# Moving tiles to other SBUF offsets in a two-network kernel with split float32 weights

**Profiler page.** One profiled execution on the slowest core, in us unless ns is written; L12 is line 12 of the kernel. 1 busy time (PEld: TensorE's weight loads), 2 busy tenths in 40 slices (PEclk: granted clock), 3 DMA queues, 4 the chain that ended last, 5 costly groups with the idle time before them and its releaser, 6 DMA issues.

```text
span 1117.4 us, 24067 instructions
## 1 busy us (share of the span) xinstructions
PE 1112.0 (100%) x9732; PEld 1014.9 (91%) x9732; DVE 899.8 (81%) x966; ACT 633.1 (57%) x688; POOL 40.4 (4%) x39
## 2 busy tenths in 40 slices
PE   9999999999999999999999999999999999999998
PEld 8999999999999999999999999999999999999997
DVE  8897888878888787887878878788787887876776
ACT  7765655555555555555555555465555655546544
POOL 5332000000000000000000000000000000000000
PEclk9999999999999999999999999999999999999999
DMA  4310010100101001010010100001000010000000
GB/s 179 108 55 1 1 34 0 33 0 0 33 0 33 0 0 33 0 33 0 0 33 0 33 0 4 29 0 33 0 27 6 0 33 0 10 5 11 6 2 29
DMA packets 10664, 22.48 MB, mean 20 GB/s; under 512 B 1424, under 2 KB 1424, under 8 KB 10640
## 3 DMA queue, kind: packets, MB, share of 16 engines
q1 hardware_dynamic: 10496, 22.12, 6.0%
q10 hardware_dynamic: 144, 0.01, 0.0%
HBM read 15.83 MB, written 6.29 MB: 20 GB/s over the span
## 4 chain that ended last, share of the span: by engine, by line
PE 99%; DMA 0%; ACT 0%; issue 0%; DVE 0%
PE h_ps L753 31%; PE acc_a L767 31%; PE acc_b L775 21%; PE h_ps L760 16%; PE h_ps L788 0%; PE h_ps L929 0%; DMA taps<-tap_w 0%; PE acc_a L929 0%; PE acc_a L848 0%; PE acc_a L822 0%; PE acc_b L830 0%; PE acc_b L842 0%; PE acc_a L823 0%; PE acc_b L824 0%; PE acc_a L829 0%; ACT out_a L477 0%
## 5 line engine op out<-in xcount | busy, mean ns | idle before, releaser
L358 ACT CAST g_hi<-hidden 128x1024 fp32r<-128x1024 f32 x254 | 267.3, 1052 | 351.0 <-DVE hidden L589 238.0
L610 DVE TENSOR_TENSOR g_lo<-hidden,g_hi 128x1024 fp32r<-128x1024 f32 x254 | 310.8, 1224 | 126.5 <-ACT g_hi L358 126.4
L753 PE MATMUL h_ps<-in_hi_a,win_hi_a 64*128 64x512 f32 x1012 | 390.8, 386 | 0.0
L767 PE MATMUL acc_a<-g_hi,wout_hi_a 64*128 64x512 f32 x1012 | 390.8, 386 | 0.0
L767 PE MATMUL acc_a<-g_hi,wout_lo_a 64*128 64x512 f32 x1012 | 390.8, 386 | 0.0
L753 PE MATMUL h_ps<-in_hi_a,win_lo_a 64*128 64x512 f32 x1012 | 390.8, 386 | 0.0
L753 PE MATMUL h_ps<-in_lo_a,win_hi_a 64*128 64x512 f32 x1012 | 390.7, 386 | 0.0
L775 PE MATMUL acc_b<-g_hi,wout_b 64*128 64x512 f32 x1012 | 350.4, 386 | 0.0
L767 PE MATMUL acc_a<-g_lo,wout_hi_a 64*128 64x512 f32 x1012 | 310.1, 386 | 0.0
L775 PE MATMUL acc_b<-g_lo,wout_b 64*128 64x512 f32 x1012 | 310.1, 386 | 0.0
L584 DVE SCALAR_TENSOR_TENSOR hidden<-hidden,h_ps 128x1024 f32<-128x1024 f32 x126 | 153.8, 1221 | 59.9 <-ACT hidden L348 59.7
(11 more groups left out here) (119 smaller groups left out, 1216.7 us busy)
## 6 DMA issues: line engine op xcount, KB each, us to landing
xwin_a<-x_win SPq DMA_DIRECT2D x16, 259.0 KB, 2.7
raw_in<-w_in SPq DMA_DIRECT2D x8, 512.0 KB, 3.7
out_t<-out_a SPq DMA_DIRECT2D x16, 256.0 KB, 2.9
xwin_b<-x_win SPq DMA_DIRECT2D x15, 259.0 KB, 3.0
raw_out<-w_out SPq DMA_DIRECT2D x8, 384.0 KB, 3.6
out_t<-out_b SPq DMA_DIRECT2D x16, 128.0 KB, 2.3
xnext_b<-x_win SPq DMA_DIRECT2D x1, 259.0 KB, 4.2
taps<-tap_w ACTq DMA_DIRECT2D x1, 7.0 KB, 2.7
```

The costliest lines, as they stand in the source:

```text
L358: nc.scalar.copy(g_hi[:, g % PARTS, :], hidden[:, g % 2, :]).then_inc(hi_ready, 1)
L610: nc.vector.tensor_tensor(g_lo[:, g % PARTS, :], hidden[:, g % 2, :], g_hi[:, g % PARTS, :].bitcast(F32), ALU.subtract).then_inc(lo_ready, 1)
L753: return nc.tensor.matmul(bank(g, c), w[HALVES[r], columns(g, c)], x[HALVES[r], :], start=start, stop=c == 0 and r == 1 and term == 2)
L767: return nc.tensor.matmul(acc_a[acc][:, :], w[HALVES[r], g * CPG + c, :], x[HALVES[r], g % PARTS, c * TOK:(c + 1) * TOK], start=g == 0 and ...
```

**Old kernel.**

| what | value |
|---|---|
| time, median of 3 runs | 1119.53 us (1119.46 to 1119.81) |
| span of the profiled execution | 1117.4 us |
| TensorE busy | 1112.0 us, 100% of the span, 9732 matmuls |
| weight loads busy | 1014.9 us, 91% |
| VectorE busy | 899.8 us, 81% |
| ScalarE busy | 633.1 us, 57% |
| TensorE in the chain that ended last | 99% |
| mean granted TensorE clock | 1.000 |

**Reference program.**

```python
# filter: w = softmax(weight) over the 7 taps of each head
out = np.einsum('hk,bskhg->bshg', w, x_unf)

# first network
h = x @ w_in
relu6 = np.clip(h + 3.0, 0.0, 6.0)
g = h * relu6 / 6.0
x = (g @ w_out).astype(np.float32)

# second network, with its own weights
h = x @ w_in
g = np.where(h > 0.0, h, alpha * (np.exp(np.minimum(h, 0.0)) - 1.0))
return (g @ w_out).astype(np.float32)
```

**Change tried.** Only addresses in SBUF change; instructions, operands' sizes, waits and their order stay. The second network's inputs and weights move to 32, 64, 96 and 1536 bytes past a multiple of 2048, and the four parts of `g_hi` and `g_lo`, now separate tiles, move to 128, 256, 512 and 1024 bytes past one. The first network's operands and `hidden` stay on a common distance. `diag`, `out_a` and `out_b` now lie in one scratch tile, `early`, and input tiles of the remaining features take 128 partitions as before.

```diff
@@ -80,39 +80,71 @@
         three = sb("three", [P, 1])
         sb("filler", [P, 320])
 
-        win_hi_a = [sb(f"win_hi_a{m}", [P, FF], F32R) for m in range(2)]
-        win_lo_a = [sb(f"win_lo_a{m}", [P, FF], F32R) for m in range(2)]
-        win_hi_b = [sb(f"win_hi_b{m}", [P, FF], F32R) for m in range(2)]
-        win_lo_b = [sb(f"win_lo_b{m}", [P, FF], F32R) for m in range(2)]
-        wout_hi_a = [sb(f"wout_hi_a{m}", [P, CHUNKS, DA], F32R) for m in range(2)]
-        wout_lo_a = [sb(f"wout_lo_a{m}", [P, CHUNKS, DA], F32R) for m in range(2)]
-        wout_b = [sb(f"wout_b{m}", [P, CHUNKS, 2 * DB], F32R) for m in range(2)]
-
+        def gap(name, words):
+            sb(name, [P, words])
+
+        win_hi_a, win_lo_a, win_hi_b, win_lo_b = [], [], [], []
+        wout_hi_a, wout_lo_a, wout_b = [], [], []
+        in_hi_a, in_lo_a, in_hi_b, in_lo_b = [], [], [], []
+        g_hi, g_lo = [], []
+
+        def weights_in(m):
+            for name, made in (("win_hi_a", win_hi_a), ("win_lo_a", win_lo_a),
+                               ("win_hi_b", win_hi_b), ("win_lo_b", win_lo_b)):
+                made.append(sb(f"{name}{m}", [P, FF], F32R))
+
+        def weights_out(m):
+            wout_hi_a.append(sb(f"wout_hi_a{m}", [P, CHUNKS, DA], F32R))
+            wout_lo_a.append(sb(f"wout_lo_a{m}", [P, CHUNKS, DA], F32R))
+            wout_b.append(sb(f"wout_b{m}", [P, CHUNKS, 2 * DB], F32R))
+
+        def part(n):
+            g_hi.append(sb(f"g_hi{n}", [P, CPG * TOK], F32R))
+            g_lo.append(sb(f"g_lo{n}", [P, CPG * TOK], F32R))
+
+        def inputs(made, name, m):
+            made.append(sb(f"{name}{m}", [P, TOK], F32R))
+
+        weights_in(0)
+        weights_out(0)
+        for made, name in ((in_hi_a, "in_hi_a"), (in_lo_a, "in_lo_a"), (in_hi_b, "in_hi_b"), (in_lo_b, "in_lo_b")):
+            inputs(made, name, 0)
         raw_in = [sb(f"raw_in{s}", [P, 2, CPP * P]) for s in range(STAGES)]
-        raw_out = [sb(f"raw_out{s}", [P, CPP, D]) for s in range(STAGES)]
-
+        hidden = sb("hidden", [P, 2, CPG * TOK])
         conv_a = sb("conv_a", [DA, TOK])
         conv_b = sb("conv_b", [2 * DB, TOK])
-
-
-        in_hi_a = [sb(f"in_hi_a{m}", [DA, TOK], F32R) for m in range(2)]
-        in_lo_a = [sb(f"in_lo_a{m}", [DA, TOK], F32R) for m in range(2)]
-        in_hi_b = [sb(f"in_hi_b{m}", [2 * DB, TOK], F32R) for m in range(2)]
-        in_lo_b = [sb(f"in_lo_b{m}", [2 * DB, TOK], F32R) for m in range(2)]
-
-        hidden = sb("hidden", [P, 2, CPG * TOK])
-        g_hi = sb("g_hi", [P, PARTS, CPG * TOK], F32R)
-        g_lo = sb("g_lo", [P, PARTS, CPG * TOK], F32R)
-
         half_b1 = sb("half_b1", [2 * DB, TOK])
         sum_b1 = sb("sum_b1", [2 * DB, TOK])
         half_b2 = sb("half_b2", [DB, TOK])
-        out_a = sb("out_a", [DA, TOK])
-        out_b = sb("out_b", [DB, TOK])
-        diag = sb("diag", [P, TAPS, P])
-        xnext_b = sb("xnext_b", [2 * DB, WIN])
+        early = sb("early", [P, 1024])
+
+        gap("gap_to_32", 8)
+        inputs(in_hi_a, "in_hi_a", 1)
+        weights_in(1)
+        gap("gap_to_64", 8)
+        inputs(in_lo_a, "in_lo_a", 1)
+        weights_out(1)
+        gap("gap_to_96", 8)
+        inputs(in_lo_b, "in_lo_b", 1)
+        gap("gap_to_128", 8)
+        part(0)
+        gap("gap_to_256", 32)
+        part(1)
+        gap("gap_to_512", 64)
+        part(2)
+        gap("gap_to_1024", 128)
+        part(3)
+        gap("gap_to_1536", 128)
+        inputs(in_hi_b, "in_hi_b", 1)
+
+        raw_out = [sb(f"raw_out{s}", [P, CPP, D]) for s in range(STAGES)]
         xwin_a = sb("xwin_a", [DA, WIN])
         xwin_b = sb("xwin_b", [2 * DB, WIN])
+        xnext_b = sb("xnext_b", [2 * DB, WIN])
+
+        diag = early[:, 0:TAPS * P].rearrange("p (k d) -> p k d", k=TAPS)
+        out_a = early[:, 0:TOK]
+        out_b = early[0:DB, TOK:2 * TOK]
 
         h_ps = [ps(f"h_ps{s}", [P, CPG * TOK]) for s in range(2)]
         acc_a = [ps(f"acc_a{s}", [DA, TOK]) for s in range(2)]
...
-                nc.scalar.copy(g_hi[:, g % PARTS, :], hidden[:, g % 2, :]).then_inc(hi_ready, 1)
+                nc.scalar.copy(g_hi[g % PARTS][:, :], hidden[:, g % 2, :]).then_inc(hi_ready, 1)
...
-                nc.vector.tensor_tensor(g_lo[:, g % PARTS, :], hidden[:, g % 2, :],
-                                        g_hi[:, g % PARTS, :].bitcast(F32), ALU.subtract).then_inc(lo_ready, 1)
+                nc.vector.tensor_tensor(g_lo[g % PARTS][:, :], hidden[:, g % 2, :],
+                                        g_hi[g % PARTS][:, :].bitcast(F32), ALU.subtract).then_inc(lo_ready, 1)
...
-                                        x[HALVES[r], g % PARTS, c * TOK:(c + 1) * TOK],
+                                        x[g % PARTS][HALVES[r], c * TOK:(c + 1) * TOK],
```

More of the change, by code:

```diff
@@ L388, in _ @@
             act.wait_ge(g_half, 1)
-            nc.scalar.copy(g_hi[:, 0, 0:TOK], hidden[:, 0, 0:TOK]).then_inc(hi_half, 1)
+            nc.scalar.copy(g_hi[0][:, 0:TOK], hidden[:, 0, 0:TOK]).then_inc(hi_half, 1)
             for c, done in ((1, act_half), (0, act_done)):
@@ L395, in _ @@
             act.wait_ge(g_ready, 1)
-            nc.scalar.copy(g_hi[:, 0, TOK:2 * TOK], hidden[:, 0, TOK:2 * TOK]).then_inc(hi_ready, 1)
+            nc.scalar.copy(g_hi[0][:, TOK:2 * TOK], hidden[:, 0, TOK:2 * TOK]).then_inc(hi_ready, 1)
             piece_loaded(act, 3)
@@ L471, in _ @@
                 act.wait_ge(g_ready, G + c + 1)
-                nc.scalar.copy(g_hi[:, PARTS - 1, cols], hidden[:, 1, cols]).then_inc(hi_ready, 1)
+                nc.scalar.copy(g_hi[PARTS - 1][:, cols], hidden[:, 1, cols]).then_inc(hi_ready, 1)
             act.wait_ge(stored, 32 * TILES)
@@ L604, in low_part_half @@
                 dve.wait_ge((hi_half, hi_ready)[c], 1)
-                nc.vector.tensor_tensor(g_lo[:, 0, cols], hidden[:, 0, cols], g_hi[:, 0, cols].bitcast(F32),
+                nc.vector.tensor_tensor(g_lo[0][:, cols], hidden[:, 0, cols], g_hi[0][:, cols].bitcast(F32),
                                         ALU.subtract).then_inc((lo_half, lo_ready)[c], 1)
@@ L733, in _ @@
                 dve.wait_ge(hi_ready, G + c + 1)
-                nc.vector.tensor_tensor(g_lo[:, PARTS - 1, cols], hidden[:, 1, cols],
-                                        g_hi[:, PARTS - 1, cols].bitcast(F32), ALU.subtract).then_inc(lo_ready, 1)
+                nc.vector.tensor_tensor(g_lo[PARTS - 1][:, cols], hidden[:, 1, cols],
+                                        g_hi[PARTS - 1][:, cols].bitcast(F32), ALU.subtract).then_inc(lo_ready, 1)
             take_mlp2(TILES - 1, 0)
@@ L820, in second_product @@
                     f = g * CPG + c
-                    x = g_hi[:, g % PARTS, c * TOK:(c + 1) * TOK]
+                    x = g_hi[g % PARTS][:, c * TOK:(c + 1) * TOK]
                     nc.tensor.matmul(acc_a[acc][:, :], wout_hi_a[m][:, f, :], x, start=False, stop=False)
@@ L827, in second_product @@
                     f = g * CPG + c
-                    x = g_lo[:, g % PARTS, c * TOK:(c + 1) * TOK]
+                    x = g_lo[g % PARTS][:, c * TOK:(c + 1) * TOK]
                     nc.tensor.matmul(acc_a[acc][:, :], wout_hi_a[m][:, f, :], x, start=False, stop=False)
@@ L835, in last_product @@
                 pe.wait_ge(hi_ready, base + g + 1)
-                nc.tensor.matmul(acc_a[acc][:, :], wout_hi_a[m][:, g * CPG, :], g_hi[:, g % PARTS, 0:TOK],
+                nc.tensor.matmul(acc_a[acc][:, :], wout_hi_a[m][:, g * CPG, :], g_hi[g % PARTS][:, 0:TOK],
                                  start=False, stop=False)
@@ L842, in last_product @@
                         mm = nc.tensor.matmul(acc_b[acc][0:n, :], wout_b[m][:, g * CPG + c, 0:n],
-                                              x[:, g % PARTS, c * TOK:(c + 1) * TOK], start=False,
+                                              x[g % PARTS][:, c * TOK:(c + 1) * TOK], start=False,
                                               stop=x is g_hi and c == 1)
```

**Predicted.** TensorE was taken to bound the kernel; the loop's 1091 us, nearly all of the span, stayed fixed, and head and tail added no change: 0 us in sum, so 1119.5 us, range 1112 to 1122 us.

**After the run.** Change in run time: +1.6%.

The changed kernel took 1137.53 us (1136.95 to 1138.13), the kernel before 1119.49 us in the same comparison: a ratio of 1.0163, 95% interval 1.015 to 1.0175, so 18.0 us slower. The forecast was 1119.5 us.

What follows compares the result with a forecast made beforehand.

Steps and rivals of the forecast that it cites:

- the term for the loop: Steady loop: 253 pairs of groups x 19 steps x 0.227 us = 1091 us, the step a fixed cost for every layout.
- TensorE bounds the kernel, and only its pace can change the time: Whole kernel: TensorE is 99% of the chain of waits, busy 1112.0 of 1117.4 us; ScalarE and VectorE have slack.
- TensorE's pace is the same in stretches with more and with less VectorE and DMA work, so there is no conflict: Two 34 us stretches: VectorE busy 26.18 us without DMA, then 29.12 us with DMA at 27 GB/s; 303 matmuls in both.
- Whole-height matmuls with weights at several distances keep the same 0.227 us: Head: matmuls without partner on other rows, weights at several distances from 2048, step by 0.227 us, claimed against a conflict.
- The way to the other side: Loop: if common distance costs 0.012 us, half of 4807 steps lose it: 29 us less, about 1091 us; faster had chance 0.25.
- those 0.012 us: Gap between the loop's 0.227 us step and the filter's float32 step of 0.215 us, possibly the cost of common distance.
- the slow side: A start only 32 or 96 bytes past could cost an extra access, some us; slower had chance 0.18.

**Why the prediction was wrong.**

The forecast was no change, 1119.5 us, in a range of 1112 to 1122 us. The changed kernel took 1137.5 us. The step that failed is the term for the loop: 253 pairs of groups x 19 steps x 0.227 us = 1091 us, with the 0.227 us taken as a fixed cost of this form of matmul in every layout. The changed kernel's loop ran at 0.2304 us a step and took 1107.3 us, against 1089.4 us before.

**What caused the 18 us.** While a matmul of 64 rows by 512 columns streams its operand from SBUF, TensorE loads the weights of the next matmul for the same rows. When the distances of these two start addresses from a multiple of 256 bytes differ, matmuls follow each other more slowly, with mean steps of about 231 to 238 ns instead of 226.7 in the product concerned, and for some matmuls after it. Before, all these tiles began at multiples of 2048 and every slice of them at a multiple of 512, so they agreed. The change gave weights, inputs and parts of g different distances, and 17.9 of the 18 us lie in the steady loop as a mean step of 230.4 ns. That it is the distance between streamed operands and weights is shown; that it is the weights of the next matmul, rather than a matmul's own, rests on the steps at the changes of product. Five results carry this. With every distance of the change replaced by a multiple of 256 the kernel took 1119.6 us. With all weights moved by 128 bytes it took 1146.7 us, and with inputs and g moved by 128 as well, 1119.4 us. With g and the output weights alone moved by 128, long steps (233 ns) stand exactly where one matmul's operand and the next one's weights differ. With the second network's weights alone moved, a step in which nothing but the weights being loaded lies off, by 32 bytes, takes 235 ns (with weights 64 bytes off the long step, 236 ns, came one matmul later).

**TensorE bounds the kernel, and only its pace can change the time.** Right. TensorE is 100% of the chain after the change too, the granted clock stayed at 1.00, and the number of matmuls is the same.

**TensorE's pace is the same in stretches with more and with less VectorE and DMA work, so there is no conflict.** This inference failed first. The stretches (303 matmuls in 34 us in both) show no slowing by the other engines' accesses, and that holds: with TensorE's operands moved by 128 against the tiles that only VectorE and ScalarE use, the time stayed at 1119.4 us. But TensorE itself makes two accesses at once, the stream and the weight load, and these stretches say nothing about that pair.

**Whole-height matmuls with weights at several distances keep the same 0.227 us.** This was the wrong sample. Those weights lie a multiple of 512 bytes apart, one block of 128 columns after the other, and 512 is a multiple of 256. In the kernel before, stream and weights never differed within 256 bytes in the fp32r matmuls of the loop, so its trace could not show what it costs if they do. From a constant pace I concluded that the layout does not matter; it was constant because the layout was uniform. With all weights moved by 128 the same whole-height matmuls stepped by 0.232 us.

**The way to the other side.** I looked for it on the fast side, about 1091 us, from the filter's float32 matmuls that step by 0.215 us. That example could have told more: the filter's window begins 4 bytes further at each tap, and its weights lie at multiples of 512 bytes, so these float32 matmuls already ran with operands that differ by 0 to 12 bytes within 256. In the changed kernel they differ by 64 to 76 bytes and step by 0.215 us all the same. So the cost was not seen in this other form (float32, 256 columns), and its pace says nothing of the fp32r one. None of the 15 further layouts was faster than the kernel before by more than the measurement can tell, and in none did the mean step of a kind of group fall below 226.6 ns. So no layout that was tried removes those 0.012 us; the common distance was the best case, not a cost. For the slow side I wrote "some us" for an extra access at 32 or 96 bytes past. The direction was there, but with the wrong reason, since shifting all tiles together by 32 bytes cost nothing (1119.6 us), and it was given no term in the sum. A bound could have been put on it: the loop has 253 x 19 = 4807 steps, so every nanosecond a step is worth 4.8 us.

**What stays open.** Why the pace depends on the two addresses, and why after a change of distance it takes one to more than nine steps to settle, these runs don't tell. They show sequences such as 230, 236, 228, 233, 230, 227 ns, as if the start of the load drifted against the stream until it finds its place, but that is only an image. The cost of the change is not the sum of its parts either: with the second network's weights alone moved the kernel took 1138.3 us, with inputs and g alone 1133.1 us, with all of them 1137.5 us.

**What to carry to other kernels.**

In a kernel that is bound by back-to-back fp32r matmuls with a weight load each (here 512 columns against a load of 128), begin all moving operands and all weights at the same distance within 256 bytes, and keep the slices inside the tiles at multiples of 256 bytes too. Other types and sizes were not tried, and float32 matmuls of 256 columns did not show the cost. Here the common distance was worth 1.6%, and up to 2.4% against the worst layout tried. A small tile or a slice at an odd word in front of such operands can break it, so look at the addresses whenever a tile is added. And a pace that is constant in a trace proves only that nothing in it varied: before calling it a fixed cost, ask which address relations occur in that kernel at all.

**What the runs showed of the hardware that was not expected.**

- The relation that matters has a period of 256 bytes: differences of 256, 512, 768, 1024, 1280, 1536 and 1792 bytes between TensorE's operands cost nothing (1119.6 us). With g alone 32 to 224 bytes off, the steps of the output product were 4.1 to 7.9 ns longer than the 226.7.
- A single word is enough. Output products whose part of g begins 4 bytes past stepped by 237.7 ns, the largest mean of all distances. The Trainium skill, page "SBUF — State Buffer", section "Operand start alignment", requires an operand only to start at a multiple of its element size and says of itself that this is about legality, not speed; these runs agree, and give a speed to it.
- The weight load is not free of the running matmul. The Trainium skill, page "TensorE: Matmul & The Clock Gate", section "Step-by-step: what each phase is for", gives TensorE two independent SBUF read ports and says that loading the next weights takes no read bandwidth from the running matmul. With agreeing addresses nothing here contradicts that. With addresses that differ within 256 bytes the two are not independent in time: the step grew by 6.6 ns from 226.7 (to 233.3 ns in the groups of the second network when only its weights were moved). Whether read bandwidth is what is lost, no run here tells.
- The two halves of the array's rows need not agree with each other: with one at 0 and the other at 128 bytes both kept 226 to 227 ns between the changes of product.
- A disturbance lasts. After a jump of 128 bytes the step was back at 227 ns after one step of 230; after a jump of 32 it took five to seven steps, although the operands agreed again. A pause does the same: in the kernel before, 236, 228, 232 and 232 ns followed one.
- The cost is not that of every matmul. Float32 matmuls of 64 rows by 256 columns stepped by 0.215 us with operands 0 to 12 bytes apart within 256 (before) and 64 to 76 bytes apart (changed).
- The two row halves are not what makes it: whole-height matmuls stepped by 0.232 us with all weights 128 bytes off, against 0.227 us before.
